# Bucket bits of hashed attention from eight matmuls a pair, with the low half of the sum compared on VectorE

### What does this kernel compute?

```python
q_bits = (np.einsum('bhsd,dk->bhsk', q, proj) > 0)      # 2 x 8 heads, 768 rows, head_dim 64, 6 bits
k_bits = (np.einsum('bhsd,dk->bhsk', k, proj) > 0)
q_bucket = np.sum(q_bits * powers, axis=-1)
k_bucket = np.sum(k_bits * powers, axis=-1)
mask = q_bucket[:, :, :, None] == k_bucket[:, :, None, :]
scores = np.where(mask, scale * q @ k.T, -1e9)
attn = softmax(scores) @ v                              # then two MLP layers on (1536, 512)
```

### What was edited?

The projection's table puts the high weights in output columns 0 to 63 and their low remainders in columns 64 to 127 of one matmul, so that two matmuls (with the high and with the low part of the input) replace three. The two halves of the sum come out in partitions 0 to 63 and 64 to 127 of the bank. ScalarE copies the second half, negated, into SBUF, and VectorE compares the first half with that copy. The code has 64 rows in place of 128; the table column and the factor of -2^100 are applied by GpSimd, in one piece of 32 rows for q and one for k.

```diff
@@ TensorE
-                for m, (w, y) in enumerate(((0, hi), (0, lo), (1, hi))):
-                    x = mm(bank[:, 0:HALF], pjm[:, 2 * n + w, :], y[:, half_cols[half]],
-                           start=n == 0 and m == 0, stop=n == 1 and m == 2)
+                for m, y in enumerate((hi, lo)):
+                    x = mm(bank[:, 0:HALF], pjm[:, 2 * n + m, :], y[:, half_cols[half]],
+                           start=n == 0 and m == 0, stop=n == 1 and m == 1)
@@ ScalarE
+            def bits_part(i, half, bank=ps_r):
+                act.wait_ge(bit_mm, 2 * i + half + 1)
+                fn(bit_low, bank[D:P, 0:HALF], ACT.Copy, scale=-1.0).then_inc(bit_part, 1)
@@ ScalarE, prologue
+                bits_part(0, 0)
                 act.wait_ge(z_ok, 2)
                 for half in range(2):
                     act.wait_ge(r_ok, half + 1)
-                    fn(qa[D:D + ROWS, 0, half_cols[half]], code[0:ROWS, half_cols[half]].bitcast(F32),
-                       ACT.Copy).then_inc(part_act, 1)
+                    fn(qa[D:D + ROWS, 0, half_cols[half]], code[0:ROWS, half_cols[half]], ACT.Identity,
+                       bias=tab[0:ROWS, P + 2:P + 3]).then_inc(part_act, 1)
+                    if half == 0:
+                        bits_part(0, 1, ps_t[:, 0, :])
@@ ScalarE, head, behind exp of tile t + 2
+                    if s == 0 and t in (3, 5) and not (i == PAIRS - 1):
+                        bits_part(i + 1, t // 5)
@@ VectorE
-                nc.vector.tensor_scalar(code[:, half_cols[half]], bank[:, 0:HALF], 0.0, tab[:, P:P + 1],
-                                        ALU.is_gt, ALU.subtract).then_inc(r_ok, 1)
+                dve.wait_ge(bit_part, 2 * i + half + 1)
+                stt(code[:, half_cols[half]], bank[0:D, 0:HALF], 0.0, bit_low,
+                    ALU.add, ALU.is_gt).then_inc(r_ok, 1)
@@ GpSimd
-                ts(code[:], code[:].bitcast(F32), tab[:, P + 1:P + 2], 1.0, ALU.mult, ALU.mult).then_inc(code_ok, 1)
+                for n, scale in enumerate((1.0, -BIG)):
+                    rows = slice(32 * n, 32 * n + 32)
+                    ts(code[rows, :], code[rows, :], tab[rows, P:P + 1], scale, ALU.subtract, ALU.mult).then_inc(code_ok, 1)
+                    pool.wait_ge(code_ok, 2 * i + n + 1)
@@ SyncE, spread of the code
-                    at = D * s + 32 * n
+                    at = 16 * s + 32 * n
```

More of the change, by code:

```diff
@@ L57 @@
 GAP = 184
-SETUP = 7
+SETUP = 11
 DIST = 128
@@ L64, in constant_table @@
 def constant_table():
-    t = np.zeros((P, P + 2), np.float32)
+    t = np.zeros((P, P + 3), np.float32)
     t[:, :P] = np.eye(P)
+    t[:, P + 1] = 1.0
     for s in range(2):
[L70 to L73, removed]
+        t[16 * s + NBITS:16 * s + ROWS, P] = 1.0
+        t[32 + 16 * s:32 + 16 * s + NBITS, P] = 1.0
+        t[32 + 16 * s:48 + 16 * s, P + 1] = -BIG
+    t[:, P + 2] = -t[:, P] * t[:, P + 1]
     return t
@@ L101, in build @@
         ones = y_f[:, 0, 0:(P + HALF) // 2].bitcast(BF16)
+        bit_low = y_f[0:D, KT - 1, 0:HALF]
         att = ExitStack()
@@ L114, in build @@
         o_part = sb("o_part", [P, 2, HALF], F32, att)
-        code = sb("code", [P, S], F32R, att)
-        tab = sb("tab", [P, P + 2], F32, att)
+        code = sb("code", [D, S], F32, att)
+        tab = sb("tab", [P, P + 3], F32, att)
         pjm = sb("pjm", [P, 4, P], F32R, att)
@@ L168, in build @@
         bit_mm = sem("bit_mm")
+        bit_part = sem("bit_part")
         code_ok, z_ok = sem("code_ok"), sem("z_ok")
@@ L347, in spread_code @@
                 for n, dst in enumerate((qa, ka)):
-                    at = D * s + 32 * n
+                    at = 16 * s + 32 * n
                     sp.dma_start(dst[D:D + ROWS, s, :].bitcast(F32),
-                                 code[at:at + ROWS, :].bitcast(F32)).then_inc(spread[s], 16)
+                                 code[at:at + ROWS, :]).then_inc(spread[s], 16)
             def next_pair(i):
@@ L360, in next_pair @@
                 load_v(i + 1)
-                wait(code_ok, i + 2)
+                wait(code_ok, 2 * i + 4)
                 spread_code(0)
@@ L395, in _ @@
             load_qk(1)
-            sp.wait_ge(code_ok, 1)
+            sp.wait_ge(code_ok, 2)
             spread_code(1)
@@ L869, in prologue @@
                 for n, sign in enumerate((-1.0, 1.0)):
-                    nc.vector.tensor_scalar(pjm[:, 2 * n, :], pj[:, n, :], sign, None, ALU.mult).then_inc(c_dve, 1)
-                dve.wait_ge(c_dve, 5)
+                    nc.vector.tensor_scalar(pjm[:, 2 * n, 0:D], pj[:, n, 0:D], sign, None, ALU.mult).then_inc(c_dve, 1)
+                    nc.vector.tensor_scalar(pjm[:, 2 * n + 1, 0:D], pj[:, n, 0:D], sign, None,
+                                            ALU.mult).then_inc(c_dve, 1)
+                    nc.vector.memset(pjm[:, 2 * n + 1, D:P].bitcast(F32), 0.0).then_inc(c_dve, 1)
+                dve.wait_ge(c_dve, 9)
                 for n, sign in enumerate((-1.0, 1.0)):
-                    stt(pjm[:, 2 * n + 1, :], pj[:, n, :], sign, pjm[:, 2 * n, :].bitcast(F32),
+                    stt(pjm[:, 2 * n, D:P], pj[:, n, D:P], sign, pjm[:, 2 * n, 0:D].bitcast(F32),
                         ALU.mult, ALU.subtract).then_inc(c_dve, 1)
@@ L1042, in prologue @@
                     pool.wait_ge(part_pool, 3 + half)
-                    ts(ka[D:D + ROWS, 0, half_cols[half]], code[32:32 + ROWS, half_cols[half]].bitcast(F32), -BIG, 1.0,
-                       ALU.mult, ALU.mult).then_inc(part_pool, 1)
+                    ts(ka[D:D + ROWS, 0, half_cols[half]], code[32:32 + ROWS, half_cols[half]],
+                       tab[32:32 + ROWS, P:P + 1], -BIG, ALU.subtract, ALU.mult).then_inc(part_pool, 1)
                 pool.wait_ge(part_act, PARTS_ACT)
@@ L1150 @@
             for r in range(2):
-                at = 64 * s + 32 * n + NBITS * r
+                at = 16 * s + 32 * n + NBITS * r
                 pj[s, :, n, at:at + NBITS] = inputs["proj"]
+                pj[s, :, n, D + at:D + at + NBITS] = inputs["proj"]
     laid["proj"] = pj.reshape(P, 2 * P)
```

### What did one profiled run look like?

The page is one execution under the profiler, slowest core; times in us unless marked ns, Lnnn a source line. Parts: engine busy times, 40 slices in busy tenths (PEclk is TensorE's granted clock), DMA queues, the critical chain, the costliest instruction groups (busy, mean ns, idle before and its releaser), DMA issues.

```text
span 762.7 us, 11615 instructions
## 1 busy us (share of the span) xinstructions
PE 755.2 (99%) x3816; PEld 648.1 (85%) x3816; DVE 673.7 (88%) x749; ACT 578.1 (76%) x1051; POOL 597.4 (78%) x506
## 2 busy tenths in 40 slices
PE   8999999999999999999999999999999999999998
PEld 5999999999998788888888888888788888888886
DVE  6899898898895999998988789989999899859984
ACT  6888888888885777686654767789888887768874
POOL 6678798788735999889876799979987687748874
PEclk9999999999999999999999999999999999999999
DMA  7645655764610133000000012211200100010001
GB/s 206 160 104 156 172 141 133 185 161 105 148 56 2 55 96 99 29 0 2 1 0 1 1 55 70 70 55 56 71 13 1 56 1 0 1 52 4 2 1 55
DMA packets 35243, 49.11 MB, mean 64 GB/s; under 512 B 3720, under 2 KB 20360, under 8 KB 35184
## 3 DMA queue, kind: packets, MB, share of 16 engines
q1 hardware_dynamic: 35184, 48.38, 23.5%
HBM read 26.42 MB, written 3.15 MB: 39 GB/s over the span
## 4 chain that ended last, share of the span: by engine, by line
PE 60%; POOL 4%; DVE 2%; issue 1%; ACT 1%; POOLq 0%
PE bank L566 10%; PE bank L567 10%; PE bank L568 10%; PE bank L593 6%; PE bank L594 5%; PE bank L595 5%; PE bank L601 5%; PE bank L603 5%; PE bank L602 5%; DVE bank L940 1%; POOL g_lo L1107 1%; POOL t_e L1099 1%; POOL t_g L1090 1%; POOL t_u L1085 0%; POOL t_g L1102 0%
## 5 line engine op out<-in xcount | busy, mean ns | idle before, releaser
L1107 POOL TENSOR_TENSOR g_lo<-t_g,g_hi 128x512 fp32r<-128x512 f32 x96 | 125.1, 1303 | 62.8 <-ACT g_hi L754 62.8
L929 DVE RECIPROCAL bank<-t_d 128x512 f32<-128x512 f32 x48 | 160.9, 3352 | 12.6 <-ACT t_d L728 12.6
L940 DVE RECIPROCAL bank<-t_e 128x512 f32<-128x512 f32 x48 | 160.8, 3351 | 1.5 <-POOL t_e L1099 1.5
L835 DVE TENSOR_SCALAR_CACHE_REDUCE prob<-ps_s 128x768 f32<-128x768 f32 x96 | 90.8, 947 | 8.6 <-PE ps_s L459 6.1
L846 DVE TENSOR_TENSOR pt_lo<-ps_t,pt_hi 128x384 fp32r<-128x384 f32 x160 | 81.7, 552 | 13.9 <-ACT pt_hi L651 13.2
L566 PE MATMUL bank<-x_hi,w_b 128*128 128x512 f32 x240 | 93.5, 390 | 0.4 <-DVE t_g L937 0.4
L567 PE MATMUL bank<-x_lo,w_b 128*128 128x512 f32 x240 | 93.4, 389 | 0.0
L568 PE MATMUL bank<-x_hi,w_b 128*128 128x512 f32 x240 | 93.4, 389 | 0.0
L633 ACT ACTIVATE prob<-prob,nmax 128x768 f32<-128x768 f32 x96 | 89.9, 937 | 2.7 <-DVE prob L835 2.3
L651 ACT ACTIVATE pt_hi<-ps_t 128x384 fp32r<-128x384 f32 x160 | 69.6, 487 | 26.9 <-PE ps_t L474 26.4
L474 PE MATMUL ps_t<-tab,prob 128*128 128x128 f32 x576 | 81.1, 276 | 1.1 <-DVE pt_lo L846 0.9
(11 more groups left out here) (135 smaller groups left out, 2059.3 us busy)
## 6 DMA issues: line engine op xcount, KB each, us to landing
w_raw<-moe_w_in_dram SPq DMA_DIRECT2D x32, 256.0 KB, 2.7
w_raw<-moe_w_out_dram SPq DMA_DIRECT2D x32, 256.0 KB, 2.7
q_raw<-q_dram SPq DMA_DIRECT2D x8, 384.0 KB, 4.6
k_raw<-k_dram SPq DMA_DIRECT2D x8, 384.0 KB, 4.8
v_raw<-v_dram SPq DMA_DIRECT2D x8, 384.0 KB, 5.1
out_dram<-w_raw SPq DMA_DIRECT2D x12, 256.0 KB, 2.2
qb<-q_hi SPq DMA_DIRECT2D x15, 192.0 KB
qa<-q_hi SPq DMA_DIRECT2D x15, 192.0 KB
```

Of the source, the lines that this page charges most:

```text
L835: nc.vector.tensor_scalar(prob[:, t % 3, :].rearrange("p (o k) -> p o k", o=2), ps_s[:, t % 2, :, 0:HALF], MASKED, FAR, ALU.min, ALU.min, ...
L929: nc.vector.reciprocal(inverse[:, :], t_d[:]).then_inc(rc_ok, 1)
L940: nc.vector.reciprocal(inverse[:, :], t_e[:, j, :]).then_inc(rc_ok, 1)
L1107: tt(g_lo[:, f % 4, :], t_g[:, f % 2, :], g_hi[:, f % 4, :].bitcast(F32), ALU.subtract).then_inc(gl_ok, 1)
```

### What were the times without the change?

| what | number |
|---|---|
| profiled execution, its own time | 764.56 us |
| its span | 762.7 us |
| TensorE (PE) busy | 755.2 us, 99% |
| VectorE (DVE) busy | 673.7 us, 88% |
| GpSimd (POOL) busy | 597.4 us, 78% |
| ScalarE (ACT) busy | 578.1 us, 76% |
| 12 to 37 us, busy PE / DVE / ACT / POOL | 23.95 / 21.92 / 20.84 / 15.19 us of 25 |
| 87 to 112 us, the same | 25.00 / 22.51 / 21.23 / 20.73 us of 25 |
| granted clock of PE in both stretches | 1.00 |

### What happened to the run time?

The kernel now needs 4.7% more time.

The changed kernel takes 800.9 us (median of four runs, 798.86 to 803.3) against 764.91 us; the ratio is 1.0471, with a 95% interval of 1.0459 to 1.0484. It is 36 us slower, where 2 us faster had been forecast.

A forecast was written before the change was run, and what follows sets the result against it. TensorE was taken to bound the attention stage, busy for all of 87 to 112 us. The sum was 764.96 - 3.9 (gain) + 2.0 (start) = 763.0 us; predicted 762.9 us, range 760.8 to 765.2.

The forecast's parts named there:

- The gain: Attention stage, TensorE: four fewer bit matmuls save 0.69 us a pair; about 0.55 us x 7 = 3.9 us left.
- The ScalarE copy and the wait of VectorE for it: Attention stage: two 0.48 us copies a pair nearly fit ScalarE's idle time; later compare costs 0.1 to 0.2 us a pair.
- The start: Before the first scores: copy, compare, copy in series, about 1 us; with slower GpSimd scaling, nearly 2 us reaches TensorE once.
- The step that failed: GpSimd's scaling of the code: two passes, each still 768 columns, take about 1.9 us in place of 0.91 us.
- The way to a slower kernel: Longer chain delays every next pair's first scores, half a microsecond beyond the gain each; about 767 us; chance of slower 0.13.

### Why was the prediction wrong?

The main cause of the 36 us is one operation: tensor_scalar with a subtract on GpSimd takes about three times as long as with multiply or add. The change moved the subtraction of the table column from VectorE to GpSimd, and two passes of 2.84 us took the place of one of 0.91 us. With these passes, and the two prologue copies that hold the same subtract, written as multiply, then add, and nothing else altered, the changed kernel took 762.87 us, 0.34% less than the kernel before (ratio 0.9966, 0.9954 to 0.9979). With two slow passes alone put into the kernel before, it took 795.65 us.

How 4.9 us of GpSimd become 36 us:

- The code of the next pair goes from VectorE through GpSimd and a DMA to the first scores of that pair. In the kernel before, a pass of 2.86 us in place of 0.91 us caused no wait after the first pair, and two of them (5.73 us with the gap between them, 4.8 us later) caused 18.7 us of waits in seven, 2.7 us each. So that chain had about 4.8 - 2.7 = 2.1 us to spare, room for passes of some 3.0 us, an estimate from these two runs.
- In the changed kernel the room is smaller. With one slow pass, with one slow and one fast, and with two slow ones, 2.93, 3.75 and 5.69 us in sum, TensorE waited 0.43, 1.2 and 3.2 us a pair: microsecond for microsecond beyond about 2.5 us. Of the 0.5 us that went, 0.4 us lie ahead of GpSimd, where the ScalarE copy was put in: its first pass starts 1.61 us behind the start of the last bit matmul (196.31 to 197.92) in place of 1.21 us (111.53 to 112.74).
- A wait of 3 us can also lower the granted clock from 1.00 to 0.50 (2.4 to 1.2 GHz) for the work behind it. It did so behind five of the seven waits; one such stretch took 4.06 us in place of 2.50. The five stretches at 0.50 sum to some 22 us, of which half, 11 us, is lost (an estimate). So 22.3 us of waiting cost some 33 us, 4.7 us a pair.
- From the first transposes that spread the row inverses to the same place six pairs later it is 167.4 us before and 191.4 after, 4.0 us a pair more: some 4.7 us for the wait and the clock, less the 0.5 us that four matmuls fewer give. The other 12.5 us are lost ahead of that. The first scores started at 13.55 us in place of 11.10; 1.05 us of this is left when the two prologue copies on GpSimd are fast, and the rest is their subtract, 1.56 us each in place of 0.50. The split of the next q and k, which waits for the code to land, came at 22.85 us in place of 15.90, TensorE waited 3.0 us for it, and then came the first of the seven waits. Both parts, 36.5 us, are all but 0.1 us of the difference of the two spans, 799.3 and 762.7 us.

The rows of these readings, kernel before:

```profile
11.10 0.41 PE L459 MATMUL ps_s<-kb,qb 128*128 128x384 f32 x1 [0.34 <-POOL ka L1043]
...
42.69 0.49 PE L443 MATMUL ps_r<-tab,rwide 128*128 128x128 f32 x3
...
210.12 0.49 PE L443 MATMUL ps_r<-tab,rwide 128*128 128x128 f32 x3
```

Changed kernel:

```profile
13.55 0.66 PE L462 MATMUL ps_s<-kb,qb 128*128 128x384 f32 x1 [3.22 <-POOL ka L1062]
...
22.85 0.83 POOL L994 TENSOR_SCALAR q_hi<-q_raw 128x768 fp32r<-128x768 f32 x1 [1.71 <-DMA ka<-code]
...
26.41 0.69 PE L434 MATMUL ps_r<-q_hi,pjm 128*128 128x384 f32 x1 [3.02 <-POOL q_lo L997]
...
55.19 0.49 PE L446 MATMUL ps_r<-tab,rwide 128*128 128x128 f32 x3
...
246.58 0.49 PE L446 MATMUL ps_r<-tab,rwide 128*128 128x128 f32 x3
```

Changed kernel with multiply, add in place of the subtract:

```profile
43.74 0.49 PE L446 MATMUL ps_r<-tab,rwide 128*128 128x128 f32 x3
...
208.05 0.49 PE L446 MATMUL ps_r<-tab,rwide 128*128 128x128 f32 x3
```

Now the steps of the prediction:

- The gain: four matmuls of 0.17 us fewer, 0.69 us a pair, of which 0.55 us were expected to be left. In the kernel with multiply, add the same six pairs took 164.3 us (43.74 to 208.05) against 167.4, so 0.52 us a pair. Right; where the 0.17 us between 0.69 and 0.52 went, no run shows by itself.
- The ScalarE copy and the wait of VectorE for it: expected to fit nearly into idle time. That same run has them all, and it is the faster kernel. Right, though the code then reaches GpSimd 0.4 us later, which takes from the room that the chain has.
- The start: about 2 us expected, 1 of them ahead of the first scores. With multiply, add the first scores started at 12.15 us, 1.05 us later than before, and the first k bits of the next pair at 23.90 in place of 22.23, 1.67 us later. Near enough for that form, far too small for the kernel as written, where 12.5 us were lost by 55 us.
- The step that failed is the sentence that GpSimd scales the code in two passes, each 768 columns, "so 0.91 us becomes about 1.9 us". It was 5.79 us. The old duration belonged to multiply, multiply; the new operation was subtract, multiply, and the trace of before had no tensor_scalar with subtract on GpSimd to price it by. The diff shows the change of operation in plain sight. That trace did have a subtract of another kind on GpSimd, a tensor_tensor of 768 columns at 1.84 us, which at least warned that 0.9 us was not certain.
- The way to a slower kernel was named rightly, a code too late for the next pair's first scores, but priced at half a microsecond a pair and 767 us, and the chance of a slower kernel at 0.13. With passes of 5.79 us in a chain that has room for about 2.5 us it cost 3.2 us of waiting a pair, and the lower clock behind such waits, for which the forecast had no term, came on top.

With 1.9 us for the passes the prediction's sum gave 2.0 us less than before, and the kernel with such passes (1.89 us) took 2.7 us less (762.87 against 765.54 us measured beside it). So what failed is the price of one operation: in the passes of every pair, and in the two prologue copies, which hold the same subtract and which the sum did not price anew.

### What carries over to other kernels?

A duration in a trace belongs to an operation with its operations and operands, not to a shape: when a change swaps multiply for subtract on an engine, look for a row of just that form, and where there is none, give the step a range as wide as the slowest form on that engine. A fixed offset can be folded into multiply, then add with a prepared column: 902 ns a pass here, as with multiply, multiply. On a chain that has little to spare, ask what happens beyond the slack: here each microsecond over it stopped TensorE for one, and with waits of 3 us the lower clock behind them added about half of that again on average, though nothing behind two of the seven.

### What did the hardware show unexpectedly?

GpSimd's tensor_scalar by its pair of operations, means from these runs:

| first, second operation | operands | rows x columns | ns |
|---|---|---|---|
| multiply, multiply | column, 1.0 | 128x768 | 916 |
| multiply, multiply | column, constant | 32x768 | 903 |
| multiply, add | constant, column | 32x768 | 903 |
| subtract, multiply | column, constant | 32x768 | 2844 |
| subtract, multiply | column, column | 64x768 | 2926 |
| subtract, subtract | column, 0.0 | 32x768 | 2846 |
| multiply, subtract | column, 0.0 | 128x768 | 2862 |
| multiply, subtract | 1.0, 0.0 | 128x768 | 2780 |

Subtract in either place costs some 1.9 us per 768 columns, with constants too, whatever the rows; add as second operation costs nothing. Even a tensor_tensor subtract of 128x768, with two tensors to read, is shorter (1836 ns). The Trainium skill, GPSIMD Engine Reference, 4.1 Engine selection, has one-input elementwise work on GpSimd at roughly line rate. For multiply and add the traces agree (514 ns for a 128x384 multiply on GpSimd in the kernel before, beside 617 ns for VectorE's 128x384 compare out of PSUM); the 2.8 us with subtract do not. Why subtract is slow, and whether add as first operation is fast, no run here shows.
